# Scoring two more groups of heads from split keys and queries in the lead of an attention and two-MLP kernel

**Profile.** How to read it: one execution, slowest core, us unless ns; L and a number is a source line. 1 busy time by engine, 2 the same in 40 slices (tenths; PEclk the granted TensorE clock), 3 DMA queues, 4 the chain that set the end, 5 groups by cost and what they waited for, 6 DMA issues and landing times.

```text
span 629.7 us, 10366 instructions
## 1 busy us (share of the span) xinstructions
PE 622.2 (99%) x3706; PEld 585.1 (93%) x3706; DVE 443.7 (70%) x703; ACT 375.9 (60%) x853; POOL 358.2 (57%) x441
## 2 busy tenths in 40 slices
PE   8999999999999999999999999999999999999997
PEld 6889999999999999999999999998999999999996
DVE  5655656354655656443577789989999799998995
ACT  4755765365544545443222577778877777778884
POOL 6999866022333334330222469887777677767774
PEclk9999999999999999999999999999999999999999
DMA  8785211052021402000343210021001100001001
GB/s 256 241 261 219 109 43 43 1 164 84 1 85 44 142 17 70 18 2 0 134 134 117 87 66 2 0 101 52 1 1 57 58 37 0 1 1 52 1 0 56
DMA packets 28972, 43.36 MB, mean 69 GB/s; under 512 B 4081, under 2 KB 19441, under 8 KB 28401
## 3 DMA queue, kind: packets, MB, share of 16 engines
q1 hardware_dynamic: 28912, 42.61, 20.4%
HBM read 36.31 MB, written 6.29 MB: 68 GB/s over the span
## 4 chain that ended last, share of the span: by engine, by line
PE 96%; ACT 1%; issue 1%; DVE 1%; POOL 0%; DMA 0%; DVEq 0%; ACTq 0%; POOLq 0%; SPq 0%
PE h_ps L1551 27%; PE y_ps L1863 21%; PE y_ps L1563 21%; PE s_ps L1551 11%; PE o_ps L1551 5%; PE o_ps L1681 3%; PE s_ps L1608 2%; PE s_ps L1630 2%; PE s_ps L1604 1%; PE o_ps L1691 1%; PE y_ps L1604 1%; PE y_ps L1651 1%; DMA consts<-in_consts 0%; PE y_ps L1630 0%; PE o_ps L1651 0%
## 5 line engine op out<-in xcount | busy, mean ns | idle before, releaser
L1551 PE MATMUL h_ps<-xT,weights 128*128 128x384 f32 x960 | 190.2, 339 | 0.4 <-DVE sq L1246 0.3
L1551 PEld LDWEIGHTS h_ps<-xT,weights 128*128 128x128 f32 x960 | 167.3, 188 | 3.7 <-issue 2.5
L1563 PE MATMUL y_ps<-hid,weights 128*128 128x384 f32 x768 | 149.7, 338 | 0.0
L1863 PE MATMUL y_ps<-weights,hid 128*128 128x512 f32 x576 | 141.9, 392 | 0.0
L1563 PEld LDWEIGHTS y_ps<-hid,weights 128*128 128x128 f32 x768 | 132.8, 188 | 0.5 <-issue 0.5
L1863 PEld LDWEIGHTS y_ps<-weights,hid 128*128 128x128 f32 x576 | 107.1, 188 | 19.4 <-POOL hid L789 0.3
L880 ACT ACTIVATE sq<-sq 128x384 f32<-128x384 f32 x64 | 33.4, 522 | 105.3 <-DVE sq L1246 105.3
L789 POOL TENSOR_TENSOR hid<-p_buf,hid 128x384 fp32r<-128x384 f32 x63 | 64.2, 1019 | 46.8 <-ACT hid L1109 46.8
L1207 DVE TENSOR_TENSOR hid<-sq,hid 128x384 fp32r<-128x384 f32 x64 | 46.5, 726 | 60.1 <-ACT hid L839 60.1
L1236 DVE RECIPROCAL s_ps<-q_buf 128x384 f32<-128x384 f32 x32 | 81.9, 2561 | 3.3
L780 POOL TENSOR_TENSOR q_buf<-h_abs,q_buf 128x384 f32<-128x384 f32 x64 | 65.5, 1024 | 18.2 <-ACT q_buf L856 15.1
(11 more groups left out here) (148 smaller groups left out, 873.5 us busy)
## 6 DMA issues: line engine op xcount, KB each, us to landing
weights_raw<-in_w_pack SPq DMA_DIRECT2D x32, 512.0 KB, 4.3
bk_raw<-in_k_pack SPq DMA_DIRECT2D x24, 256.0 KB, 3.6
q_pair<-in_q_pack SPq DMA_DIRECT2D x21, 256.0 KB, 3.5
bv<-in_v_pack SPq DMA_DIRECT2D x24, 128.0 KB, 2.6
y_scratch<-xT SPq DMA_DIRECT2D x2, 1536.0 KB, 6.0
xT<-y_scratch SPq DMA_DIRECT2D x2, 1536.0 KB, 6.5
out_y<-out_stage SPq DMA_DIRECT2D x3, 768.0 KB, 3.6
inv_cols<-in_q_pack SPq DMA_DIRECT2D x3, 256.0 KB, 3.4
```

Source lines behind the costliest of these rows:

```text
L1551: ins = nc.tensor.matmul(by_tile(bank), weights[:, i, wp, W_IN, t * P:(t + 1) * P], x_part(parity, xp, t), start=(t == 0 and n == 0), stop ...
L1563: ins = nc.tensor.matmul(y_ps[:, m, 0:NT], weights[:, i, wp, W_OUT, m * P:(m + 1) * P], hid[:, i % 2, gp, :], start=(i == 0 and n == 0), s ...
L1863: ins = nc.tensor.matmul(y_bank(turn, t), hid2[:, i % RING, gp, t * P:(t + 1) * P], weights[:, i, wp, W_OUT, :], start=(i == 0 and n == 0) ...
```

**Timings so far.**

| what | value |
|---|---|
| time, median of 3 (range) | 631.87 us (631.77 to 632.49) |
| the profiled execution: time, span | 631.54 us, 629.7 us |
| TensorE matmul busy | 622.2 us, 99% of the span |
| VectorE, ScalarE, GpSimd busy | 443.7, 375.9, 358.2 us |
| busy from 20 to 35 us: TensorE, VectorE, ScalarE, GpSimd | 15.0, 9.8, 9.9, 13.9 us |
| granted TensorE clock | 1.00 in every stretch asked for |
| keys of one group, issue to landing | 3.6 us, median |
| queries of one group, issue to landing in the lead | 4.0 us, median |

**Computes.**

```python
# q, k, v: (2 batches, 8 heads, 768 rows, 64); n_sink 4, window 128
scores = q @ k.T / sqrt(64)
keep = (key < n_sink) | ((0 <= row - key) & (row - key < window))
a = softmax(where(keep, scores, -1e9))
x = (a @ v) as (1536 rows, 512)
x = relu(x @ w_in) ** 2 @ w_out                    # 512 -> 2048 -> 512
h = x @ w_in2
g = (a0 + a1*h + a2*h**2 + a3*h**3) / (1 + |b0|*|h| + |b1|*h**2 + 1e-6)
out = g @ w_out2                                   # 512 -> 2048 -> 512
```

**Change tried.** Groups 6 and 7 (units 24 to 31) are scored by the two fp32r matmuls too. Their raw keys no longer go to the ring of raw keys but to a buffer of their own, which lies in the second half of xT, unused at that time; so their loads wait for no scores. ScalarE makes the high halves of their keys (behind slots 18 and 22) and queries (behind slots 19 and 23), VectorE the low halves (behind slots 19 and 21, 23 and 25). GpSimd splits the keys of groups 4 and 5 instead of those of groups 6 and 7, earlier in its order, and weight 4 goes behind the splits. The scores of group 6 wait for VectorE's low halves and for GpSimd's split.

```diff
+    RAW = 6
+        early_mem = ExitStack()
+        sb("first_slots", [P, QT, 2, KC, P], F32, early_mem)
+        early_keys = sb("early_keys", [P, 2, GROUP, P], F32, early_mem)
+        early_mem.close()
         xT = sb("xT", [P, 2 * QT, 2, KC, P], F32R)
...
+        def raw_keys(k):
+            if RAW <= k < EARLY:
+                return early_keys[:, k - RAW, :, :]
+            return bk_raw[:, heads_of(k), own_cols(k)]
... SyncE, load_k
-                elif 4 <= k:
+                elif EARLY <= k:
+                    sp.wait_ge(u_scored, GROUP * (k - 3))
+                    sp.wait_ge(bk_low, 2 * (k - EARLY + 1))
+                elif 4 <= k < RAW:
                     sp.wait_ge(u_scored, GROUP * (k - 1))
-                sp.dma_start(bk_raw[:, heads_of(k), own_cols(k)], k_pack[k]).then_inc(k_loaded[k % 4], 16)
+                sp.dma_start(raw_keys(k), k_pack[k]).then_inc(k_loaded[k % 4], 16)
... SyncE, order of the loads
                 for k in range(4, EARLY + 2):
-                    load_k(k)
-                    load_q(k)
+                    for n in range(k if k < RAW else k + 1, min(k + 1 if k < RAW - 1 else k + 2, EARLY + 2)):
+                        load_k(n)
+                        load_q(n)
                     load_weights(0, k - 2)
... GpSimd, split_kq
+                pool.wait_ge(u_scored, GROUP * (k - 1))
... GpSimd, order
-                for i in range(5):
-                    weight_high(0, i)
-                    weight_low(i, w_high, i + 1)
+                weight(0)
                 pool.wait_ge(ks_loaded, 16)
-                for split in (split_earlier, split_kq):
-                    for k in (EARLY, EARLY + 1):
-                        split(k)
-                for i in range(5, EARLY_W):
+                split_earlier(RAW - 2)
+                weight(1)
+                split_earlier(RAW - 1)
+                for i in (2, 3):
+                    weight(i)
+                for k in (EARLY, EARLY + 1):
+                    split_kq(k)
+                for i in range(4, EARLY_W):
+                    weight(i)
... ScalarE
+                def keys_high(k):
+                    act.wait_ge(k_loaded[k % 4], 16 * (k // 4 + 1))
+                    nc.scalar.activation(bkT[:, heads_of(k), own_cols(k)], raw_keys(k), ACT.Copy
+                                         ).then_inc(bk_high_early, 1)
+                def queries_high(k):
+                    wait_queries(act, k)
+                    nc.scalar.activation(bq_hi[:, k % 2, :], queries(k), ACT.Copy).then_inc(bq_high, 1)
...
                     for qt in done_at(s):
                         tile_out(qt)
+                    for k in range(RAW, EARLY):
+                        if s == GROUP * (k - 1) - 2:
+                            keys_high(k)
+                        if s == GROUP * (k - 1) - 1:
+                            queries_high(k)
... VectorE
+                def keys_low(k):
+                    dve.wait_ge(bk_high_early, k - RAW + 1)
+                    nc.vector.tensor_tensor(bkT[D:P, heads_of(k), own_cols(k)], raw_keys(k)[D:P],
+                                            bkT[D:P, heads_of(k), own_cols(k)].bitcast(F32), ALU.subtract
+                                            ).then_inc(kq_early, 1)
+                def queries_low(k):
+                    dve.wait_ge(bq_high, k - RAW + 1)
+                    nc.vector.tensor_tensor(bq_lo[:, k % 2, :], queries(k), bq_hi[:, k % 2, :].bitcast(F32),
+                                            ALU.subtract).then_inc(kq_early, 1)
...
+                    for k in range(RAW, EARLY):
+                        if s == GROUP * (k - 1) - 1:
+                            keys_low(k)
+                        if s == GROUP * (k - 1) + 1:
+                            queries_low(k)
... TensorE, score
-                    if k < EARLY:
+                    if k < RAW:
                         pe.wait_ge(k_loaded[k % 4], 16 * (k // 4 + 1))
                         wait_queries(pe, k)
+                    elif k < EARLY:
+                        pe.wait_ge(kq_early, 2 * (k - RAW + 1))
+                        pe.wait_ge(bk_low, 2 * (k - RAW + 1))
...
-                if k < EARLY:
+                if k < RAW:
                     ins = nc.tensor.matmul(score_bank(u)[:, cols], queries(k)[:, at], bk_raw[:, m, cols],
```

More of the change, by code:

```diff
@@ L340, in build @@
         bk_high = sem("bk_high")
+        bk_high_early = sem("bk_high_early")
+        kq_early = sem("kq_early")
+        bq_high_pool = sem("bq_high_pool")
         bk_low = sem("bk_low")
@@ L675, in split_kq @@
                 wait_queries(pool, k)
+                pool.wait_ge(u_scored, GROUP * (k - 1))
                 r = k % 2
                 pool.tensor_scalar(bq_hi[:, r, :], queries(k), 1.0, 0.0, ALU.mult, ALU.add
-                                   ).then_inc(bq_high, 1)
+                                   ).then_inc(bq_high_pool, 1)
                 split_k(heads_of(k), own_cols(k), bk_low)
                 lows[0] += 1
-                pool.wait_ge(bq_high, k - EARLY + 1)
+                pool.wait_ge(bq_high_pool, k - EARLY + 1)
                 pool.wait_ge(bk_low, lows[0])
@@ L689, in split_earlier @@
             def split_earlier(k):
-                pool.wait_ge(k_loaded[(k - 2) % 4], 16 * ((k - 2) // 4 + 1))
-                for cols in (own_cols(k - 2), slice(0, SINK_CAP)):
+                pool.wait_ge(k_loaded[k % 4], 16 * (k // 4 + 1))
+                for cols in (own_cols(k), slice(0, SINK_CAP)):
                     split_k(heads_of(k), cols, bk_low)
@@ L699, in banded, with weight @@
             def banded():
-                for i in range(5):
+                def weight(i):
                     weight_high(0, i)
                     weight_low(i, w_high, i + 1)
+                weight(0)
                 pool.wait_ge(ks_loaded, 16)
-                for split in (split_earlier, split_kq):
-                    for k in (EARLY, EARLY + 1):
-                        split(k)
-                for i in range(5, EARLY_W):
-                    weight_high(0, i)
-                    weight_low(i, w_high, i + 1)
+                split_earlier(RAW - 2)
[7 more added lines that the diff above has]
+                    weight(i)
                 def halves(p):
@@ L1916 @@
     q_pack = np.concatenate([q_pack, q_pack], axis=1)
-    q_pack[0:8, dim:, :] = 0.0
+    q_pack[0:6, dim:, :] = 0.0
     ks_pack = k_cols[:, :, :, 0:SINK_CAP].transpose(0, 2, 1, 3).reshape(n_batch, dim, n_heads * SINK_CAP)
```

**Forecast.** The kernel was taken as bound by TensorE, busy for 99% of the span. Delays of 2.8 us in the lead against 2.0 us saved, carried to the end, gave 632.7 us, with a range of 630.6 to 634.4.

**After the run.** About level: a run takes 0.37% more time than it did.

The kernel after takes 634.11 us (median of 8 runs, 633.92 to 635.55) against 632.13 us (8 runs, 631.60 to 632.64) for the kernel before on the same chips. The ratio is 1.0037, with a 95% interval of 1.0027 to 1.0047. The change makes the kernel slower by about 2.0 to 2.3 us, where 0.8 us was forecast. The profiled execution took 634.14 us with a span of 632.4 us and a granted clock of 1.00.

What follows compares the result with a forecast made beforehand.

Steps and rivals of the forecast that it cites:

- the end of the lead hangs on ScalarE: End of lead: TensorE's weighing at 37.54 waited for ScalarE's copy of unit 27, ended at 37.47, after 0.45 us idle.
- the size of the delays: In the lead: ScalarE's and VectorE's added work and the placement delay it by an estimated 2.8 us, carried to the end.
- the late copy for unit 17: ScalarE waits for group 6's keys, so its copy for unit 17 starts at about 25.3, a microsecond late; TensorE's weighing waits.
- VectorE's subtraction behind slot 21: In the lead: it delays the scores of unit 22 and the copy of unit 20 by 0.8 us.
- The second stall: VectorE's subtraction behind slot 21 holds up the scores of unit 22 and the copy of unit 20 by 0.8 us.
- the 2.0 us taken as saved: Scores of units 24 to 31: eight units save 8 x 0.25, about 2.0 us of TensorE.
- the price: TensorE's chain: a raw unit adds 0.51 us, two split units 0.50 together, so a split unit costs about 0.25.
- The wait for the keys: Group 6's keys, issued at about 20.9, land at 24.5 to 24.9; ScalarE wants them at 24.0.
- GpSimd's new order: GpSimd does the same work in another order, and weight 4 still comes before its use; no delay was given.

Runs made afterwards that it cites:

- first run without halves: The change with zeros for the halves of groups 6 and 7, VectorE's memset ahead of its first mask step: 634.41 us, ratio 1.0028 to the kernel before.
- another kernel with the same memset: The change with zeros for the halves and one float32 product a unit for units 24 to 31: 633.76 us, ratio 1.0032 to the kernel before.

**Why the prediction was half right.**

**The main cause.** The high and low halves of two groups' keys and queries, made by ScalarE and VectorE inside the lead, hold up a pipeline in which TensorE needs both engines at every step. With the halves left out (zeros in their place), and all else of the change in place, the kernel took 631.91 us against 631.93 for the kernel before; with them it took 634.11 against 632.13. The cheaper matmuls, which should have paid for them, brought almost nothing.

**Right: the direction, and that the end of the lead hangs on ScalarE.** The prediction said slower, by ScalarE's and VectorE's delays. The first MLP's first matmul moved from 38.59 to 40.91 us, by 2.32 us, and the span followed with 2.7, since TensorE is busy almost without a gap from there on. The outcome, slower by over 0.2%, had been given a chance of 0.34, less than the 0.45 for a change within 0.2%.

**Near, in part by luck: the size of the delays.** They were put at 2.8 us, of which only the late copy for unit 17 (a microsecond) and VectorE's subtraction behind slot 21 (0.8) had a figure. Against the run without halves they cost 1.90 us between the scores of units 20 and 24 (6.91 against 5.01) and 0.92 us from there to the first MLP (9.38 against 8.46), together 2.82. Against the kernel before, with the scores of units 24 to 31 put back to one float32 product, they cost 2.36 us up to the first MLP (40.95 against 38.59). The second stall was as forecast: the subtraction for the low queries, begun at 29.63 us, put the reading of unit 22's scores at 30.23 and the copy of unit 20 at 30.59, for which TensorE idled 0.22 us. A third had no term: VectorE's subtraction for the keys behind slot 19. It took 1.15 us, and with the keys loaded early TensorE idled 0.89 us behind it. Two sizes were also too small: the keys landed 4.5 us after their issue where 3.6 to 4 were assumed, and VectorE's four subtractions, taken at 0.78 us each, took 1.15, 0.69, 0.95 and 1.05.

**Wrong: the 2.0 us taken as saved.** This step made the forecast 0.8 instead of 2.0 to 2.3 us, for two reasons. The smaller one is the price: 0.51 us for a single raw unit was set against half of the 0.50 of two split units in a row. Like against like, it is 0.51 against 0.30 for a single unit and 0.46 against 0.25 in a pair, 0.21 us a unit and about 1.7 for eight. The larger one is that all eight units were counted in full, as if TensorE alone set the pace of that stretch. Without any halves the stretch from unit 24 to the first MLP shrank by 0.56 us (9.02 to 8.46): the first four cheap units saved 0.88, and 0.32 was lost again from unit 28 on, where TensorE waited for VectorE and ScalarE and stood 0.65 us in front of the weighing behind unit 27's copy. With the halves in place, giving TensorE its old float32 price back cost 0.3 us by the medians (634.42 against 634.11, ratios 1.0040 and 1.0037, no difference that can be told from noise) and moved the first MLP by 0.04 us. The prediction had a hint, for it noted that this weighing waited for ScalarE in the kernel before, and that scores saved just ahead of it bring nothing. It did not draw the consequence for the sum. (The 0.45 us that it read there is idle time of the weight loads; the matmuls waited only 0.05 in the kernel before, so the limit was near and not yet reached.) Put together, the starts of the three kernels give 0.21 us late at unit 20, less 0.15 for the rest of that stretch, plus 1.90, less 0.56, plus 0.92, which is the 2.32 us by which the first MLP came later. These are differences of the same starts and must add up, so the sum checks nothing; it shows how the loss is shared out.

**The wait for the keys was one part, not the cause.** The prediction gave it a microsecond at the weighing of unit 17. The stall was there (ScalarE waited 1.18 us, TensorE 0.63). With the keys put out five microseconds earlier the kernel still took 633.90 us, because VectorE's subtraction of 1.26 us then held the scores of unit 20 instead. So the wait was worth 0.2 to 0.8 us of the loss.

**GpSimd's new order was harmless, as forecast.** The run without the halves has it and lost nothing (ratio 1.0003, 0.9993 to 1.0012). With the halves left out and the old price of the scores, the stretches up to the first MLP were together 0.22 us longer than before, so a small cost is not ruled out.

**Open.** ScalarE's copies alone made 633.47 us and VectorE's subtractions alone 633.24 us. The losses of 1.5 and 1.3 us are not additive to the 2.0 of both, and how they share the loss can't be said more closely. Without the halves the first MLP began 0.32 us earlier than before and the whole kernel ended no earlier; where that went is not shown. The halves behind a load that lands early and in the gaps of both engines at once weren't tried.

**What to carry to other kernels.**

- In a pipeline where three engines hand each unit on, a cheaper step on the busiest engine is worth only what the others let through. Before counting a saving in full, look for the first wait of that engine behind the stretch, and whether it is the matmuls or only the weight loads that wait: here the weight loads' 0.45 us of idle at the end of the lead already named ScalarE, and with cheaper scores the matmuls idled 0.65 us there.
- Compare prices of the same form: two units in a row add less each than a single one (0.46 against 0.51 us raw, 0.25 against 0.30 split).
- Work given to an engine that is busy two thirds of the time is not free when it stands in program order ahead of what the next engine waits for. One instruction of 1.15 or 1.26 us where the units follow each other at 1.1 us is a stall, whatever the average says.
- When stand-in data replaces work in an experiment, check in the trace that the stand-in delays nothing: here a memset of 0.91 us ahead of the first mask made a run 634.41 us, and 631.91 with the memset behind the path test (ratios 1.0028 and 1.0003).

**What the runs showed of the hardware.**

- VectorE's subtraction of two SBUF operands and GpSimd's hold each other up. VectorE's took 1.15 us beside a pair of GpSimd's subtractions, whose pair took 1.87 us, where the same pair took 1.42 us beside no VectorE subtraction (in the run with ScalarE's copies alone). VectorE's took 0.69 us when it began at 29.63, ahead of GpSimd's next subtraction, which began at 29.71 and took 1.19 us (0.70 in a stretch without VectorE's). The Trainium skill, "SBUF — State Buffer", section "SBUF: two separate sides", says that the two engines lock a shared pair of ports for the whole instruction and that whichever starts first gets it. These rows agree in kind: an instruction that begins while the other engine's is under way grows by most of the time that is left of it. In size they fall a little short of a full wait. GpSimd's subtraction begun at 29.71 had 0.61 us of VectorE's ahead of it and grew by 0.49. VectorE's begun at 25.87 had 0.60 us of GpSimd's (25.75 to 26.47) ahead of it and took 1.15 us, 0.46 more than the 0.69 us of the 128x512 subtraction that had begun first.
- An issue on the DMA queue took 1.62 us for group 6's keys, the third 256 KB transfer put out within 1.3 us, where most took 0.43 to 0.62 us; ScalarE, which waited for the keys, began 4.5 us after it. Being third does not decide it: in the run with the keys put out early, the third of such a row took 0.44 us at 15.73 and 1.41 us at 20.55.
- In the first run without halves, whose zeros delayed VectorE's first pass over scores by 1.1 us, the scores of small units added 0.53 us each in the profiled execution, where they added 0.28 in another kernel with the same memset. From 9 to 14 us the other matmuls cost about double too: one turning of a unit's probabilities 0.21 us instead of 0.11, one weighing 0.32 instead of 0.17. The record of the granted clock shows 1.00 for that stretch. Its nine executions scatter from 633.0 to 635.2 us with mean granted clocks from 0.995 to 1.000, in no order between the two. No run here isolates the reason.
